# Storing the first tile's rows of stage 1 on their own, a later split of the second weights, another cut of x, and five products on zeros

### What does this kernel compute?

```python
def _attn_ref(x):                     # x: 2 x 3008 x 256
    X = np.fft.fft(x, axis=1)
    X = np.fft.fft(X, axis=2)
    return X.real.astype(np.float32)

def _moe_ref(x, w_in, w_out):         # beta = 1
    h = x @ w_in
    g = np.where(h >= beta, h, np.where(h <= -beta, 0.0, (h + beta) ** 2 / (4.0 * beta)))
    return g @ w_out

def _moe2_ref(x, w_in, w_out):
    h = x @ w_in
    g = np.maximum(0.01 * h, h)
    return g @ w_out
```

### Which lines change?

SyncE stores 16 of the 96 partitions of each batch 0 chunk (those of tile 0) first, waits for these stores, and loads z; the other 80 partitions are stored between the loads that follow. The chunks of x are loaded as 64 and 30 partitions rather than 80 and 14, and the first part no longer waits for the padding. `split_wo(0)` moves behind `split_x1(0)` on ACT and DVE, and its load behind the z loads. PE multiplies a zeroed `xm` five times before it waits for the first operands. Eight `s1` buffers stay, two of them now in `wraw`; the constants move out of the early region.

```diff
-XCUT = 80
+XCUT = 64
+WARM = 5
...
-            for i in (2, 3, 1, 4, 5, 6, 7):
-            s1[i] = sb(f"s1_{i}", [96, 2, 512], F32, early)
+        s1 = {i: sb(f"s1_{i}", [96, 2, 512], F32, early) for i in (0, 2, 3, 4, 5, 1)}
+        for i in (6, 7):
+            s1[i] = wraw[i - 6][0:96, :].rearrange("p (a f) -> p a f", a=2)
...
+            FIRST = GROUPS * 4
+
+            def store_first(c):
+                sp.wait_ge(s1_copied, c + 1)
+                sp.dma_start(sc_v[0:FIRST, c * CH:(c + 1) * CH, :],
+                             s1[c][0:FIRST, :, :].rearrange("p a (n d) -> p (a n) d", d=D)).then_inc(first_out, 16)
...
             def store_stage1(c):
                 bt, i, b = c // NCH, c % NCH, s1_buf(c)
+                done = FIRST if bt == 0 else 0
                 sp.wait_ge(s1_copied, c + 1)
...
+            load_x_top(0)
             for c in range(NCH):
-                load_x(c)
+                if c + 1 < NCH:
+                    load_x_top(c + 1)
+                load_x_rest(c)
             sp.dma_start(c_raw[:], coltf.rearrange("(k p) c -> p k c", p=P)).then_inc(c_in, 16)
             load_wi(0)
-            for c in range(4):
-                store_stage1(c)
-            load_wi(1)
-            for c in range(4, NCH):
-                store_stage1(c)
             for q in range(2):
                 load_tw(q, q)
-            load_wo(0)
-            store_m(0)
-            for b in range(NCH):
-                sp.wait_ge(s1_out[b], 16)
+            load_wi(1)
+            for c in range(NCH):
+                store_first(c)
+            sp.wait_ge(first_out, 16 * NCH)
             for q in range(2):
                 load_z(q, q, 0)
+            for c in range(2):
+                store_stage1(c)
+            store_m(0)
+            load_wi(2)
             load_m(0)
+            load_wo(0)
             store_m(1)
-            load_wi(2)
+            store_stage1(2)
+            load_m(1)
             load_wi(3)
-            load_m(1)
+            load_x(NCH)
+            store_stage1(3)
+            load_x(NCH + 1)
+            store_stage1(4)
             load_wo(1)
-            for c in range(NCH, NCH + 4):
-                load_x(c)
-            for t in range(2, QUARTERS):
-                load_wo(t)
+            load_x(NCH + 2)
+            store_stage1(5)
+            load_x(NCH + 3)
+            for c in range(6, NCH):
+                store_stage1(c)
+            load_wo(2)
             for c in range(NCH + 4, 2 * NCH):
                 load_x(c)
+                if c == NCH + 5:
+                    load_wo(3)
...
+            pe.wait_ge(zeros_done, 1)
+            for i in range(WARM):
+                mm(p_se[:, 0:PAIRS], xm[:, 0:P], xm[:], start=True, stop=True)
             pe.wait_ge(f_in, 16)
...
-            for kind in range(2):
-                fold_out(0, kind)
-            split_wo(0)
-            for kind in range(2):
-                fold_out(1, kind)
+            for t in range(2):
+                for kind in range(2):
+                    fold_out(t, kind)
...
             split_x1(0, True)
+            split_wo(0)
...
+            nc.vector.memset(xm[:], 0.0).then_inc(zeros_done, 1)
             nc.vector.memset(half[:], 0.5)
...
             nc.vector.tensor_copy(xm[:], p_se[:, PAIRS:2 * PAIRS]).then_inc(xm_in, 16)
+            split_wo(0)
```

More of the change, by code:

```diff
@@ L81, in fft_mlp_mlp @@
         early = ExitStack()
+        c_raw, f_raw, m_row = sb("c_raw", [P, 2, CW], F32), sb("f_raw", [P, P], F32), sb("m_row", [1, 512], F32)
         x_raw = [sb(f"x_raw{i}", [P, CH, D], F32, early) for i in range(6)]
-        c_raw = sb("c_raw", [P, 2, CW], F32, early)
         wi_raw, wo_raw = sb("wi_raw", [P, 2, FF], F32, early), sb("wo_raw", [P, FB, D], F32, early)
         x_raw += [sb(f"x_raw{i}", [P, CH, D], F32, early) for i in range(6, NCH)]
-        s1 = {0: sb("s1_0", [96, 2, 512], F32, early)}
-        f_raw, m_row = sb("f_raw", [P, P], F32, early), sb("m_row", [1, 512], F32, early)
-        for i in (2, 3, 1, 4, 5, 6, 7):
-            s1[i] = sb(f"s1_{i}", [96, 2, 512], F32, early)
+        s1 = {i: sb(f"s1_{i}", [96, 2, 512], F32, early) for i in (0, 2, 3, 4, 5, 1)}
+        for i in (6, 7):
+            s1[i] = wraw[i - 6][0:96, :].rearrange("p (a f) -> p a f", a=2)
         early.close()
@@ L107, in fft_mlp_mlp @@
         x_in = [sem(f"x_in{b}") for b in range(NCH)]
+        zeros_done, first_out = sem("zeros_done"), sem("first_out")
         x_pad, z_fold, z_edge = [sem("x_pad0"), sem("x_pad1")], sem("z_fold"), sem("z_edge")
@@ L212, in _, with load_x_top, load_x_rest @@
             x_v = x.rearrange("b (p i) d -> (b p) i d", i=HALF)
-            def load_x(c):
+            def load_x_top(c):
+                bt, i, b = c // NCH, c % NCH, c % NCH
+                if bt == 1:
+                    sp.wait_ge(st1_done, i + 1)
+                sp.dma_start(x_raw[b][0:XCUT, :, :], x_v[bt * NB:bt * NB + XCUT,
+                                                         i * CH:(i + 1) * CH, :]).then_inc(x_in[b], 16)
+            def load_x_rest(c):
                 bt, i, b = c // NCH, c % NCH, c % NCH
@@ L217, in load_x @@
                     sp.wait_ge(x_pad[b % 2], b // 2 + 1)
[L218 to L222, removed]
-            sc_v = scratch.rearrange("(q i) d -> q i d", i=HALF)
+                sp.dma_start(x_raw[b][XCUT:NB, :, :], x_v[bt * NB + XCUT:(bt + 1) * NB,
+                                                          i * CH:(i + 1) * CH, :]).then_inc(x_in[b], 16)
+            def load_x(c):
+                load_x_top(c)
+                load_x_rest(c)
+            sc_v = scratch.rearrange("(q i) d -> q i d", i=HALF)
+            FIRST = GROUPS * 4
[3 more added lines that the diff above has]
+                             s1[c][0:FIRST, :, :].rearrange("p a (n d) -> p (a n) d", d=D)).then_inc(first_out, 16)
             def store_stage1(c):
                 bt, i, b = c // NCH, c % NCH, s1_buf(c)
+                done = FIRST if bt == 0 else 0
                 sp.wait_ge(s1_copied, c + 1)
-                sp.dma_start(sc_v[bt * 96:(bt + 1) * 96, i * CH:(i + 1) * CH, :],
-                             s1[b][:].rearrange("p a (n d) -> p (a n) d", d=D)).then_inc(s1_out[b], 16)
+                sp.dma_start(sc_v[bt * 96 + done:(bt + 1) * 96, i * CH:(i + 1) * CH, :],
+                             s1[b][done:96, :, :].rearrange("p a (n d) -> p (a n) d", d=D)).then_inc(s1_out[b], 16)
             def load_wi(t):
@@ L335, in slot @@
                     store_m(FOLD_SLOT[g - 2][0])
+                if g == 5:
+                    for b in range(NCH):
+                        sp.wait_ge(s1_out[b], 16)
                 c = batch1_chunk(g, 5)
@@ L639, in copy_stage1 @@
                 if c >= NCH:
+                    act.wait_ge(first_out, 16 * NCH)
                     act.wait_ge(s1_out[b], 16 * s1_before(c))
```

### What does the profiler show before the change?

One profiled execution on the slowest core, in us unless ns is written; L12 is line 12 of the kernel. 1 busy time (PEld: TensorE's weight loads), 2 busy tenths in 40 slices (PEclk: granted clock), 3 DMA queues, 4 the chain that ended last, 5 costly groups with the idle time before them and its releaser, 6 DMA issues.

```text
span 1028.7 us, 17737 instructions
## 1 busy us (share of the span) xinstructions
PE 1006.0 (98%) x6008; PEld 881.2 (86%) x6008; DVE 779.4 (76%) x1502; ACT 512.9 (50%) x920; POOL 231.6 (23%) x184
## 2 busy tenths in 40 slices
PE   7799899999999999999999999999999999999997
PEld 3576788888888888888888888888888888889997
DVE  1599788877877877877887787787787787787654
ACT  4365555544544544544544554554454454454443
POOL 1000122222222222222222222222222222223210
PEclk9799999999999999999999999999999999999999
DMA  9852210200200010010020010020020020010000
GB/s 277 259 167 72 87 63 6 52 2 1 45 12 0 18 38 0 5 51 0 5 51 0 5 51 0 5 51 0 5 51 0 4 52 0 0 25 1 2 21 16
DMA packets 25099, 38.62 MB, mean 38 GB/s; under 512 B 3327, under 2 KB 16522, under 8 KB 25070
## 3 DMA queue, kind: packets, MB, share of 16 engines
q1 hardware_dynamic: 25070, 38.25, 13.3%
HBM read 25.76 MB, written 12.47 MB: 37 GB/s over the span
## 4 chain that ended last, share of the span: by engine, by line
PE 96%; DVE 2%; DMA 1%; ACT 1%; issue 0%; SPq 0%; ACTq 0%
PE p_h L417 25%; PE p_y2a L417 14%; PE p_y2b L417 14%; PE p_eo L417 13%; PE p_y1a L417 13%; PE p_y1b L417 13%; PE p_so L417 2%; PE p_se L417 1%; DMA wo_raw<-w_out 0%; DMA x_raw<-x 0%; DVE g_lo L831 0%; DVE h L864 0%; ACT s L642 0%; DVE h L891 0%; SPq L265 0%
## 5 line engine op out<-in xcount | busy, mean ns | idle before, releaser
L395 POOL TENSOR_TENSOR g_lo<-g,g_hi 128x512 fp32r<-128x512 f32 x176 | 227.8, 1294 | 756.5 <-DVE g_lo L831 754.5
L712 ACT ACTIVATE g<-p_h 128x512 f32<-128x512 f32 (+1 forms) x184 | 109.1, 593 | 260.2 <-PE p_h L417 260.2
L859 DVE SCALAR_TENSOR_TENSOR e_full<-xm,w1m,p_eo 128x256 f32<-128x256 f32 x183 | 87.9, 480 | 180.9 <-PE p_eo L417 180.6
L719 ACT CAST g_hi<-g 128x512 fp32r<-128x512 f32 (+1 forms) x192 | 117.6, 613 | 181.7 <-DVE g L837 181.7
L891 DVE SCALAR_TENSOR_TENSOR h<-a,h 128x512 f32<-128x512 f32 (+1 forms) x192 | 157.1, 818 | 0.0
L417 PE MATMUL p_h<-y_hi,wi_hi 128*128 128x512 f32 (+1 forms) x368 | 144.1, 392 | 0.8 <-ACT y_hi L745 0.8
L703 ACT ACTIVATE a<-h,half 128x512 f32<-128x512 f32 (+1 forms) x192 | 136.9, 713 | 15.7 <-DVE h L882 15.7
L417 PE MATMUL p_h<-y_hi,wi_lo 128*128 128x512 f32 (+1 forms) x368 | 143.7, 390 | 0.0
L417 PE MATMUL p_h<-y_lo,wi_hi 128*128 128x512 f32 (+1 forms) x368 | 142.4, 392 | 0.0
L837 DVE TENSOR_TENSOR g<-p_h,g 128x512 f32<-128x512 f32 (+1 forms) x184 | 124.9, 679 | 8.7 <-ACT g L712 7.8
L864 DVE TENSOR_TENSOR h<-h,a 128x512 f32<-128x512 f32 (+1 forms) x192 | 129.7, 675 | 1.8 <-ACT a L703 1.8
(11 more groups left out here) (119 smaller groups left out, 2120.7 us busy)
## 6 DMA issues: line engine op xcount, KB each, us to landing
stage_scratch<-s SPq DMA_DIRECT2D x16, 384.0 KB, 4.5
z<-stage_scratch SPq DMA_DIRECT2D x24, 256.0 KB, 3.4
out<-y_out SPq DMA_DIRECT2D x46, 128.0 KB, 2.3
x_raw<-x SPq DMA_DIRECT2D x16, 320.0 KB
tw<-twid SPq DMA_DIRECT2D x24, 128.0 KB, 3.3
wi_raw<-w_in SPq DMA_DIRECT2D x4, 512.0 KB, 6.0
wo_raw<-w_out SPq DMA_DIRECT2D x4, 512.0 KB, 8.9
wraw<-w_in SPq DMA_DIRECT2D x4, 512.0 KB, 4.2
```

What stands on the lines that cost most here:

```text
L395: nc.gpsimd.tensor_tensor(g2_lo[l2 % 2][:, 0:w], g2[l2 % 2][:, 0:w], f32(g2_hi[l2 % 2][:, 0:w]), ALU.subtract).then_inc(g2_lo_done, 1)
L712: nc.scalar.mul(g2[n2 % 2][:, 0:w], h2_bank(n2)[:, 0:w], 0.01).then_inc(leak_done, 1)
L719: nc.scalar.copy(g2_hi[n2 % 2][:, 0:w], g2[n2 % 2][:, 0:w]).then_inc(g2_hi_done, 1)
L859: nc.vector.scalar_tensor_tensor(e_full[n % 2][:], xm[:], w1m[:, f:f + 1], eo_bank(n)[:, 0:PAIRS], ALU.mult, ALU.add).then_inc(e_done, 1)
```

### How long did it take before?

| | |
|---|---|
| time, median of 3 runs | 1028.73 us (1028.61 to 1030.07) |
| time of the profiled execution | 1030.49 us |
| its span | 1028.7 us |
| mean granted TensorE clock | 0.988 |
| PE busy | 1006.0 us (98%) |
| DVE busy | 779.4 us (76%) |
| ACT busy | 512.9 us (50%) |

### Did it help?

New time over old: 0.9963, so close to no change.

| | before | after |
|---|---|---|
| median beside each other, 20 runs each | 1030.67 us (1028.38 to 1031.93) | 1026.50 us (1024.40 to 1030.36) |
| time of the profiled execution | 1030.49 us | 1026.06 us |
| its span | 1028.7 us | 1024.2 us |
| mean granted TensorE clock | 0.988 | 0.991 |
| PE busy | 1006.0 us | 1005.7 us |

The ratio is 0.9963, with a 95% interval of 0.9955 to 0.9971: the change makes the kernel 3.8 us faster (3.0 to 4.6). The kernel before took 1028.73 us in the three runs that stand above, and 1030.67 us in the larger set that ran beside the change; the ratio is what counts.

A forecast was written before the change was run, and what follows sets the result against it. A chain of transfers holds stage 2; behind it work is DVE-bound, then PE-bound. 1028.7 - 4.8 (zf earlier) + 0.2 (moved split) = 1024.1, less a little for the chance of the clock: 1023.6 us, range 1020.8 to 1026.4.

The forecast's parts named there:

- Five products on zeros, run before the first x lands, take the ramp of stage 1: Start of stage 1 on PE: products on zeros take the first chunk's ramp while x is in flight, worth about 2.5 us.
- The first x some 0.5 us earlier: Start of stage 1: the first 64 partitions need no padding, which may bring another 0.5 us; stage 1 ends near 19.5.
- The small stores, of tile 0's rows alone, bring z to 27.3 us: Before stage 2: storing only 16 of 96 partitions ahead of the z loads takes about 2 us off the store.
- The folds end near 28.9: Before stage 2: moving the split frees ACT and DVE; zf is ready near 29.7 instead of 34.5, about 4.8 us earlier.
- Their first uses are several units on: Queue after the z loads: later weights and x come after more stores, but are first used several units on; no cost counted.
- The rival to the forecast: Remaining stores and queue waits delay the second weights' first load, stalling DVE and PE by 6 us: 1030; slower 0.05.
- Half clock after PE's wait, and the early start passing to the end: From stage 2 on: PE idles some 3.5 us, half clock again (2 to 3 us more if not); early start passes on.
- The moved split costs 0.2 us: DVE in early stage 2: the split, 1.23 us, falls mostly into its wait for the first hidden products, costing 0.2 us.

### Why was the prediction too optimistic on the start and right on the sign?

The forecast was 1023.6 us, 5.1 us under the 1028.73 us known then, with a range of 1020.8 to 1026.4; measured were 1026.50 us and a gain of 3.8 us (3.0 to 4.6). The direction was right. The size was off in two ways that partly cancel: the start gave less than forecast, and the full pipeline gave something that was not forecast. That the measured gain comes near the forecast one is luck to that extent. The level moved besides: the kernel before itself took 1030.67 us in the runs beside the change.

**Main cause of the measured gain.** It is two gains of about 2 us, and only one of them was forecast. Stage 2 starts 2.0 us earlier (34.54 to 32.53 us) and 2.1 us of lead are left at 106 us. The other comes from taking three buffers out of a region that is freed and used again: all buffers of the layers that are placed there later (activations, the second layer's weights) moved from 32 bytes past a multiple of 64 onto a multiple of 64, and each tile of the full pipeline takes 80.36 us instead of 80.61. With nothing but a 32-byte unused buffer in the kernel before, tiles took 80.36 us and the time fell by 0.29% (0.17 to 0.41); with 4.6 KB of unused buffers, by 0.19% (0.09 to 0.30). Over the tiles from the second on that is the 2.4 us by which the lead grew in the trace. The forecast took the pace of the full pipeline as given and passed over the lines that move buffers.

The moved split alone brings nearly as much of an early start: with nothing but that move, in the kernel before, stage 2 started 1.7 us earlier, 2.34 us of lead were left at 106 us, and the time fell by 0.37% (0.24 to 0.51), as much as with the whole change and its better pace. The rest of the change won time in stage 1 and lost it again in the queue, in the two steps that failed below.

**Five products on zeros, run before the first x lands, take the ramp of stage 1, whose first products are slow: right.** The first four products of stage 1 took 1.10, 0.86, 0.86 and 0.86 us instead of 2.04, 1.71, 1.42 and 0.86, a gain of 2.35 us where 2.5 was forecast. Without the zeros stage 2 started 2.0 us later, and the kernel was 0.08% under the kernel before rather than 0.37%. That the ramp is TensorE's clock fits, but is not shown directly: 1.71 us is twice the 0.86 us of later products, and the trace's records of the granted clock begin only at 10.97 us before and at 5.58 us after, at full clock; PEclk shows 1.00 for the time ahead of them, where nothing is recorded.

**The first x some 0.5 us earlier: wrong, it is 0.6 us later.** The first products start at 6.83 us rather than 6.22. They wait for both parts of the first chunk, and its second part went out no earlier than before, at 2.47 us against 2.46, since the second chunk's first part was put ahead of it in the queue; it is larger now (30 partitions against 14) and took 4.22 us to land instead of 3.62. Which of the two made it slower, its size or its place, was not separated. Stage 1 ended at 20.81 us, not near 19.5. In the kernel before (the chain that ended last):

```profile
2.46 3.62 DMA x_raw<-x
```

**The small stores, of tile 0's rows alone, bring z to 27.3 us: about right, and not what ended last.** The two z loads went out from 23.82 us on instead of 27.96, and took 2.6 to 3.5 us, so z was there by about 27.8 us. Something else ended later.

**"The folds end near 28.9": the step that failed.** The last folds of the weights had to be done before z is folded for stage 2. The forecast named the wait, the second fold's row copy behind the store of the first sums, and the two big stores in front of it, but gave it too little. That store of 2 KB, queued behind 640 KB, took 4.55 us, the row copy ran at 30.33 us, and the last fold ended near 31.8 us; stage 2 started at 32.53 us instead of the forecast 29.7. Issued ahead of the big stores, the same store took 1.97 us and stage 2 started at 30.39 us. The Trainium skill (DMA: Bandwidth & Descriptors, section Queues, rings and completion order) says that each DMA engine consumes a queue's descriptors in ring order; the 4.55 us against 1.97 us agree.

**"Their first uses are several units on": the second step that failed.** The forecast put the delay of later weights and x at nothing for this reason. It is true of the weights and of x, but tile 1's z stands behind them. The 2.6 MB of stage 1 that had gone out before tile 0's z now go out between later loads, the DMA engines are full from 38 to 58 us (before, from 40 to 54), and the sums of the third fold and then tile 1's z come out of that queue late: that z went out at 60.24 us instead of 55.74, and the lead of 2.33 us in unit 0 had shrunk to 0.65 us in unit 7. With the store of the first sums put first, so that stage 2 started another 2.1 us earlier, unit 7 waited 7.4 us on DVE and 9.6 us on ACT for tile 1's z, and the whole gain of the start was gone: the kernel ran 0.23% under the kernel before, no more than the shift of addresses alone gives. With the loads of four x chunks and one quarter of weights moved behind tile 1's z, those waits were gone and the kernel ran 0.90% (0.72 to 1.07) under the kernel before: 9.3 us, the better pace of the tiles included. The rival to the forecast had named delayed loads, but put the stall at the second weights' first load, and gave it 6 us; the waits came at tile 1's z.

**Half clock after PE's wait, and the early start passing to the end: right, where tile 1's z did not hold.** The forecast was an idle time of some 3.5 us and half clock again; PE waited 4.9 us for zf and then fell to half clock (0.50) until about 43 us. In the kernel with both repairs (the sums' store first, tile 1's z ahead of the loads) PE waited 2.8 us, and the granted clock was full up to about 32 us, 1.7 us into stage 2, and 0.50 from there to 38.8 us. There the early start passed on: stage 2 began 4.3 us earlier than in the kernel before (30.25 us), its first product was read 5.8 us earlier in unit 0 (37.04 against 42.88 us), and 6.3 us earlier in unit 15 (87.20 against 93.45 us); the better pace adds to that.

**The moved split costs 0.2 us: it cost nothing that shows.** It fills DVE's wait for PE's first hidden product, which ends at 40.41 us; DVE goes from the split straight to that product and reads it 0.14 us after its end. Before, the two stood 0.13 us apart (42.75 and 42.88 us). DVE's timeline after the change:

```profile
39.38 1.22 DVE L834 TENSOR_TENSOR wo_lo<-wo_raw,wo_hi 128x1024 fp32r<-128x1024 f32 x1
40.55 0.48 DVE L893 SCALAR_TENSOR_TENSOR e_full<-xm,w1m,p_eo 128x256 f32<-128x256 f32 x1
```

### What carries over to other kernels?

When transfers are put off so that one can go first, write down what else stands behind them in the same queue: small stores that another engine waits for, and the next tile's loads, not only the loads that were moved. Remove the first wait on a chain and look for the one that stood right behind it before counting the gain. Run each part of a change of many parts alone: here one part alone measured as much as the whole. And compare the pace of the steady part of two traces, not only the place where the change was made: a line that allocates can move every buffer behind it.

### What did the runs show of the hardware that was not expected?

How buffers lie to 64 bytes in SBUF, the on-chip memory, changed the pace of a PE-bound pipeline by 0.31% (80.61 to 80.36 us per tile): two traces with the old addresses gave the one figure, the six with a shift of 32 or 4,640 bytes the other, whatever else differed, and within a trace the tiles of the full pipeline agree to 0.03 us. Which buffer and which engine's accesses make the difference was not separated.

Single executions of these kernels scatter (the kernel before from 1027.88 to 1031.66 us on one chip), part of it in the early tiles: the time from tile 0's y_lo to tile 1's is 82.2 to 82.4 us in the traces of before, after and four of the variants, and 81.0 to 81.1 us in two others, where a stretch at half clock near 110 us is missing. In the trace of before it is this one:

```profile
108.00:112.00 4.00, 1.68 (x7) 1.69 (x8) 3.46 (x8) 2.25 (x5) 0.00 (x0) 0.74 0.76 227
```
